# A token-mirror fold for the real two-dimensional transform of a fused attention and mixing kernel

**Trace summary.** One profiled execution on the slowest core, in us unless ns is written; L12 is line 12 of the kernel. 1 busy time (PEld: TensorE's weight loads), 2 busy tenths in 40 slices (PEclk: granted clock), 3 DMA queues, 4 the chain that ended last, 5 costly groups with the idle time before them and its releaser, 6 DMA issues.

```text
span 593.4 us, 8951 instructions
## 1 busy us (share of the span) xinstructions
PE 574.7 (97%) x3551; PEld 482.8 (81%) x3551; DVE 305.6 (52%) x620; ACT 200.3 (34%) x458; POOL 198.1 (33%) x193
## 2 busy tenths in 40 slices
PE   6999998999999999989999999999999999999997
PEld 4767777888888889979998888888888888888886
DVE  6999979967485553997799111132110123111112
ACT  5898855433242323242343432220110120110110
POOL 7899987634233230461015644500000000000000
PEclk9999999999999999999999999999999999999999
DMA  8998011221000020320004333101000001000001
GB/s 194 265 231 257 3 54 53 63 81 35 1 2 0 2 80 9 107 72 0 2 1 142 107 107 85 58 1 71 1 0 1 0 1 45 27 0 1 0 1 71
DMA packets 10441, 33.11 MB, mean 56 GB/s; under 512 B 1424, under 2 KB 2064, under 8 KB 10384
## 3 DMA queue, kind: packets, MB, share of 16 engines
q1 hardware_dynamic: 10080, 32.15, 19.1%
q10 hardware_dynamic: 320, 0.39, 0.2%
HBM read 29.39 MB, written 3.15 MB: 55 GB/s over the span
## 4 chain that ended last, share of the span: by engine, by line
PE 73%; DVE 15%; POOL 5%; issue 3%; DMA 2%; ACT 1%; SPq 1%; DVEq 0%; POOLq 0%
PE banks L1006 71%; DVE e_sb L754 3%; DVE x L797 2%; DVE pt_own L782 1%; POOL x_lo L507 1%; DVE pt_prev L783 1%; DMA q_in<-qT 1%; POOL e_sb L486 1%; DVE x L793 1%; DVE fold_lo L869 1%; POOL x_f L519 1%; PE banks L1094 1%; POOL p_sb L500 1%; DVE bn L908 1%; PE banks L1181 1%
## 5 line engine op out<-in xcount | busy, mean ns | idle before, releaser
L987 DVE SCALAR_TENSOR_TENSOR h_lo<-banks,h_hi 128x512 fp32r<-128x512 f32 x48 | 33.2, 692 | 199.8 <-ACT h_hi L726 199.8
L726 ACT ACTIVATE h_hi<-banks 128x512 fp32r<-128x512 f32 x48 | 28.7, 598 | 212.1 <-PE banks L1006 212.1
L1006 PE MATMUL banks<-w_hi,h_hi 128*128 128x512 f32 x192 | 75.7, 394 | 0.0
L1006 PE MATMUL banks<-un_hi,w_hi 128*128 128x512 f32 x192 | 75.2, 392 | 0.4 <-DVE un_lo L939 0.4
L1006 PE MATMUL banks<-un_lo,w_hi 128*128 128x512 f32 x192 | 75.0, 391 | 0.0
L1006 PE MATMUL banks<-w_lo,h_hi 128*128 128x512 f32 x192 | 74.9, 390 | 0.0
L1006 PE MATMUL banks<-un_hi,w_lo 128*128 128x512 f32 x192 | 74.8, 390 | 0.0
L1006 PE MATMUL banks<-w_hi,h_lo 128*128 128x512 f32 x192 | 74.8, 390 | 0.0
L305 POOL TENSOR_TENSOR w_lo<-stage_mlp,w_hi 128x512 fp32r<-128x512 f32 x32 | 41.2, 1309 | 61.1 <-ACT w_hi L291 61.1
L1006 PE MATMUL banks<-tok_hi,z_hi 128*128 128x512 f32 x192 | 50.3, 343 | 0.8 <-DVE z_lo L847 0.8
L1006 PE MATMUL banks<-tok_lo,z_hi 128*128 128x512 f32 x192 | 50.1, 342 | 0.0
(11 more groups left out here) (136 smaller groups left out, 1193.0 us busy)
## 6 DMA issues: line engine op xcount, KB each, us to landing
stage_mlp<-w SPq DMA_DIRECT2D x16, 512.0 KB, 3.5
v_sb<-v SPq DMA_DIRECT2D x8, 576.0 KB, 21.2
stage<-w_tok SPq DMA_DIRECT2D x6, 768.0 KB, 4.3
out<-u SPq DMA_DIRECT2D x11, 256.0 KB, 2.1
k_in<-kT SPq DMA_DIRECT2D x14, 198.0 KB, 15.1
q_in<-qT SPq DMA_DIRECT2D x14, 192.0 KB, 16.4
stage<-dft_s SPq DMA_DIRECT2D x3, 768.0 KB, 4.4
stage<-w_theta SPq DMA_DIRECT2D x2, 512.0 KB, 12.2
```

The costliest lines, as they stand in the source:

```text
L726: nc.scalar.activation(h_hi[:, g % 3], bank[UP_BANK[g % 3]][:], ACT.Relu).then_inc(hhi_done, 1)
L987: nc.vector.scalar_tensor_tensor(out=h_lo[:, g % 3], in0=bank[UP_BANK[g % 3]][:], scalar=0.0, in1=h_hi[:, g % 3].bitcast(F32), op0=ALU.max ...
L1006: return pe.matmul(o, lhsT, rhs, start=start, stop=stop, skip_group_check=True)
```

**Timings so far.**

- time, median of 3 (lowest to highest): 596.22 us (595.78 to 596.89)
- the profiled execution's own time: 595.1 us
- its span: 593.4 us, granted clock 1.00
- TensorE busy: 574.7 us, 97%
- VectorE, ScalarE, GpSimd busy: 305.6, 200.3, 198.1 us
- stretch 229.00 to 325.00 (channel mixes 0 to 3 and the transform), 96.0 us: VectorE busy: 82.8 us
- stores of the output, issue to landing: 2.1 us
- chain of waits that ended last, share of TensorE: 73% of the span

**Reference program.**

```python
def _moe_ref(x, ...):        # last lines
    u = x + y
    return (u + np.maximum(u @ w_ch, 0.0)).astype(np.float32)

def _moe2_ref(x, w_ch1, w_ch2):
    X = np.fft.fft(x, axis=1)            # 768 tokens
    X = np.fft.fft(X, axis=2)            # 512 features
    mixed = np.real(X).astype(np.float32)
    u = x + mixed
    mu = np.mean(u, axis=-1, keepdims=True)
    var = np.mean((u - mu) ** 2, axis=-1, keepdims=True)
    un = (u - mu) / np.sqrt(var + 1e-06)
    ch = np.maximum(un @ w_ch1, 0.0) @ w_ch2
    return (u + ch).astype(np.float32)
```

**Modification.** The fold moves from features to tokens. `x2` is kept in mirrored order, GpSimd makes sums and differences of the tokens t and 768-t, and the feature transform takes the sums for the cosine spectrum and the differences for the sine spectrum, with one extra single-row part for token 384 (`mid`). Its tables are widened on ScalarE and GpSimd by a copy and a negation. A token tile gives a cosine and a sine part for 128 values of t; their difference belongs to row t and their sum, with the features reversed, to row 768-t, so 6 tiles stand in place of 12, each with 8 transposes, and row 0 of each batch is made apart. GpSimd combines the parts from copies that ScalarE makes; VectorE adds `x2` and takes the statistics. Rows of a tile in direct order fall on descending token numbers and are stored by an indirect scatter from GpSimd, the mirrored ones by an ordinary store. ORDER, the places of the first four normalised tiles and the order of the last products change too.

```diff
-        spec_hi = [at(f"spec_hi{b}", A + b * 2 * SZ_X, [P, 2, NH, D], F32R) for b in range(B)]
-        spec_lo = [at(f"spec_lo{b}", A + b * 2 * SZ_X + SZ_X, [P, 2, NH, D], F32R) for b in range(B)]
+        FREQ = HALF_D + 2
+        spec_hi = [[at(f"spec_hi{b}{cs}", A + b * 2 * SZ_X + cs * 3104, [P, NH, (FREQ, HALF_D)[cs]], F32R)
+                    for cs in range(2)] for b in range(B)]
+        spec_lo = [[at(f"spec_lo{b}{cs}", A + b * 2 * SZ_X + SZ_X + cs * 3104, [P, NH, (FREQ, HALF_D)[cs]], F32R)
+                    for cs in range(2)] for b in range(B)]
+        parts_sb = at("parts_sb", A + 2 * SZ_X + 6208, [P, 2, FREQ + HALF_D])
...
-        fold_hi = [at(f"fold_hi{b}", B0 + 24576 + b * 24576, [P, 2, 2, S], F32R) for b in range(B)]
-        fold_lo = [at(f"fold_lo{b}", B0 + 36864 + b * 24576, [P, 2, 2, S], F32R) for b in range(B)]
+        fold_hi = [at(f"fold_hi{b}", B0 + 24576 + b * 24576, [P, 2, ND, HALF_S], F32R) for b in range(B)]
+        fold_lo = [at(f"fold_lo{b}", B0 + 36864 + b * 24576, [P, 2, ND, HALF_S], F32R) for b in range(B)]
...
+            if chunks[c][0] == "dft_s":
+                table = src[:, 0:4 * HALF_S].rearrange("p (t c i) -> p t c i", t=2, c=2)[:, ::-1, :, HALF_S // 2::-1]
+                to_hi, to_lo = [x[:, c - first["dft_s"]].rearrange("p c (i t) -> p t c i", t=2) for x in (cs_hi, cs_lo)]
+                return [(table, to_hi, to_lo)]
...
-        ORDER = ([("ch", 0), ("ch", 1), ("ch", 2), ("dft_d", 0), ("ch", 3)] + [("dft_s", t) for t in range(NH)]
-                 + [("dft_d", 1)] + [("dft_s", t) for t in range(NH, B * T_B)])
+        ORDER = ([("ch", 0), ("ch", 1), ("ch", 2), ("dft_d", 0), ("ch", 3), ("dft_s", 0), ("dft_s", 1), ("dft_d", 1)]
+                 + [("dft_s", t) for t in range(2, B * NH)])
+        PARTS = 2 * NH + 1
+        DOWN_ORDER = (0, 2, 1, 3)
...
+        UN_AFTER = {2: (0,), 3: (1,), 4: (2, 3)}
...
+        def spec_part(b, i):
+
+            if i == 2 * NH:
+                return bank[6 if b else 0][0:1, 0:FREQ], mid_hi[b][0:1], mid_lo[b][0:1]
+            j, cs = i // 2, i % 2
+            banks_ = ((0, 1), (2, 3), (4, 5)) if b == 0 else ((2, 4), (6, 7), (0, 1))
+            return bank[banks_[j][cs]][:, 0:(FREQ, HALF_D)[cs]], spec_hi[b][cs][:, j], spec_lo[b][cs][:, j]
...
+                b, m = t // T_B, t // 2 % NH
+                if t % 2:
+                    for i, cols in enumerate(out_parts(t)):
+                        sp.wait_ge(o_done, n + 1 + i)
+                        rows = out[b, HALF_S + m * P:HALF_S + (m + 1) * P]
+                        sp.dma_start(rows[:, cols], u2[:, t, cols]).then_inc(o_out, 16)
+            sp.wait_ge(o_out, 16 * (B * NH + 1))
+            sp.wait_ge(o_scattered, 16 * B * NH)
 
...
+
+            def fold(k):
+
+                b, m = k // ND, k % ND
+                pool.wait_ge(x2_done, b * 2 * ND + ND + m + 1)
+                if k >= 2:
+                    pool.wait_ge(foldlo_done, k - 1)
                 else:
                     pool.wait_ge(mixed_mm, B * NS)
-                nc.gpsimd.tensor_tensor(fold_f[:, eo], x2[:, b, 0:2, cols], x2[:, b, 2:4, cols],
-                                        ALU.subtract if eo else ALU.add).then_inc(fold_done, 1)
-
-            for f in range(NF):
-                if f == 0:
-                    pool.wait_ge(d_mm, 2 * B * NH)
-                    pool.wait_ge(specf_done, B * NH)
-                    pool.wait_ge(speclo_done, B * NH)
-                if f == AHEAD:
-                    pool.wait_ge(s_mm, B * T_B)
-                    pool.wait_ge(u2_done, B * T_B)
+                left, right = x2[:, b, m, S - 2:HALF_S - 1:-1], x2[:, b, m, HALF_S - 1:0:-1]
+                to = fold_f[:, k % 2]
+                nc.gpsimd.tensor_tensor(to[:, 0, 1:HALF_S], left, right, ALU.add)
+                nc.gpsimd.tensor_tensor(to[:, 1, 1:HALF_S], left, right, ALU.subtract)
+                nc.gpsimd.tensor_copy(to[:, :, 0], x2[:, b, m, ::1 - S]).then_inc(fold_done, 1)
+
+            def mixed_rows(t):
+
+                pool.wait_ge(spart_done, t + 1)
+                if t >= 2:
+                    pool.wait_ge(u2_done, 2 * (t - 1))
+                c_part, s_part = parts_sb[:, t % 2, 0:HALF_D], parts_sb[:, t % 2, FREQ:FREQ + HALF_D]
+                mx = mixed[:, t % 2]
+                nc.gpsimd.tensor_tensor(mx[:, 0:HALF_D].rearrange("p (i e) -> p i e", e=2), by_freq(c_part),
+                                        by_freq(s_part), ALU.subtract)
+                nc.gpsimd.tensor_tensor(mx[:, D:HALF_D:-1].rearrange("p (i e) -> p i e", e=2), by_freq(c_part),
+                                        by_freq(s_part), ALU.add).then_inc(mixed_step, 1)
+                nc.gpsimd.tensor_copy(mx[:, HALF_D:HALF_D + 1],
+                                      parts_sb[:, t % 2, HALF_D:HALF_D + 1]).then_inc(mixed_done, 1)
+
+            for k in range(B * ND):
+                fold(k)
+            for t in range(B * NH):
+                mixed_rows(t)
+                if t == 2:
+                    pool.wait_ge(d_mm, B * PARTS)
+                if t >= 2:
+                    split_mlp(pool, t - 2)
+            pool.wait_ge(s_mm, B * NH)
+            pool.wait_ge(u2_done, B * T_B)
+            for f in range(AHEAD, NF):
                 split_mlp(pool, f)
+
...
+                if t % 2 == 0:
+                    pool.wait_ge(o_done, n + 1)
+                    nc.gpsimd.indirect_dma_start(
+                        rows, bass.IndirectOffsetOnAxis(ap=token_of[:, t // 2:t // 2 + 1], axis=0),
+                        u2[:, t], None).then_inc(o_scattered, 16)
 
 
...
+            def mirror_table():
+                src = stage[first["dft_d"] % 2][:, 0:4 * HALF_D].rearrange("p (e k c i) -> p e k c i", e=2, k=2, c=2)
+                nc.scalar.copy(cd_hi[:, 2:4, :, 0:P], src[:, 0])
+                nc.scalar.mul(cd_hi[:, 2:4, :, P:HALF_D], src[:, 1], -1.0)
+                nc.scalar.copy(cd_hi[:, 2:4, 0, HALF_D:FREQ], src[:, 0, :, 1, 0:2])
+
+            def round_fold(k):
+                b, m = k // ND, k % ND
+                act.wait_ge(fold_done, k + 1)
+                nc.scalar.copy(fold_hi[b][:, :, m], fold_f[:, k % 2]).then_inc(foldhi_done, 1)
+
+            def round_spec(b, i):
+                act.wait_ge(d_mm, b * PARTS + i + 1)
+                src, hi, _ = spec_part(b, i)
+                nc.scalar.copy(hi, src).then_inc(spechi_done, 1)
+
+            def copy_parts(t):
+                b, m = t // NH, t % NH
+                act.wait_ge(c_mm, t + 1)
+                if t == 0:
+                    act.wait_ge(x2_done, B * 2 * ND)
+                if t >= 2:
+                    act.wait_ge(mixed_done, t - 1)
+                nc.scalar.copy(parts_sb[:, t % 2, 0:FREQ], bank[0][:, 0:FREQ]).then_inc(cpart_done, 1)
+                if m == 0:
+                    act.wait_ge(zero_mm, b + 1)
+                    if b:
+                        act.wait_ge(row_done, 2 * b)
+                    row = bank[7][0:1]
+                    nc.scalar.copy(mixed_zero[0:1, 0:HALF_D].rearrange("p (i e) -> p i e", e=2), by_freq(row[:, 0:HALF_D]))
+                    nc.scalar.copy(mixed_zero[0:1, HALF_D:HALF_D + 1], row[:, HALF_D:HALF_D + 1])
+                    nc.scalar.copy(mixed_zero[0:1, D - 1:HALF_D:-2], row[:, P:HALF_D])
+                    nc.scalar.copy(mixed_zero[0:1, D - 2:HALF_D:-2], row[:, 1:P]).then_inc(zero_done, 1)
+                act.wait_ge(s_mm, t + 1)
+                nc.scalar.copy(parts_sb[:, t % 2, FREQ:FREQ + HALF_D], bank[1][:, 0:HALF_D]).then_inc(spart_done, 1)
...
+            def rest_spec(b, i):
+                dve.wait_ge(spechi_done, b * PARTS + i + 1)
+                src, hi, lo = spec_part(b, i)
+                nc.vector.tensor_tensor(lo, src, hi.bitcast(F32), ALU.subtract).then_inc(speclo_done, 1)
+
+            def sum_rows(t):
+
+                b, m = t // NH, t % NH
                 mx = mixed[:, t % 2]
-
-                nc.vector.tensor_tensor(mx[:, 0:HALF_D].rearrange("p (i e) -> p i e", e=2), cos_v, sine, ALU.subtract)
-                nc.vector.tensor_tensor(mx[:, D:HALF_D:-1].rearrange("p (i e) -> p i e", e=2), cos_v, sine,
-                                        ALU.add).then_inc(mixed_done, 1)
-                if t:
-                    nc.vector.bn_stats(bn[:, t - 1], u2[:, t - 1]).then_inc(bn_done, 1)
                 dve.wait_ge(mixed_done, t + 1)
-
-                nc.vector.tensor_copy(mx[:, 0:HALF_D + 1:HALF_D], cosine[:, 0:HALF_D + 1:HALF_D]).then_inc(edge_done, 1)
-                if t:
-                    dve.wait_ge(bn_done, t)
-                    nc.vector.bn_aggr(meanvar[:, t - 1], bn[:, t - 1]).then_inc(stats_done, 1)
-                dve.wait_ge(edge_done, t + 1)
-                nc.vector.tensor_tensor(u2[:, t], mx[:, 0:D], bank[4 + t % 2][:], ALU.add).then_inc(u2_done, 1)
-                if t == B * T_B - 1:
-                    dve.wait_ge(u2_done, t + 1)
```

(203 more changed lines are left out.)

135 lines of the change are left out of this document (56 added, 79 removed).

**Predicted.** TensorE was taken to bound the kernel from first feature transform to first up projection; -6 - 2 + 3 + 1.5 + 2 = -1.5 us, taken as -3.5, gave 592.7 us, between 588.5 and 598.0.

**Outcome.** Slower: a run takes 0.7% more time than it did.

The changed kernel takes 599.55 us (598.52 to 602.62, 8 runs); the kernel before, on the same chip, 595.82 us (594.50 to 596.89, 8 runs). The ratio is 1.007, 95% interval 1.0048 to 1.0092: 3.7 us slower, where 3.5 us faster was forecast. The profiled execution took 599.5 us, its span is 597.8 us.

A forecast was written before the change was run, and what follows sets the result against it.

The forecast's parts named there:

- TensorE's work: First feature transform to first up projection: token tiles from 30.8 to 22 us, middle row adds 2.9, in all 6 us less.
- The wait ahead of the first feature transform: TensorE's 2.16 us wait for the folded tensor: about 2 us of it goes, as VectorE loses combining and adding work.
- The new waits: TensorE: near 3 us before the second feature transform, 1.5 before the first token tile, some 2 for the last normalised tile.
- The allowance: On the whole sum: -1.5 us taken as -3.5, as part of the wait ends under turned tiles and VectorE has slack.
- No term for the clock: TensorE's stretch: the prediction summed work and waits in us and gave no amount for a lower clock.
- The end: End of kernel: moves little, as scattered tiles come before the last one, which leaves by an ordinary store of 2.1 us.
- The strongest way to the other side: GpSimd's combination 3 us a tile, not 1.6; sums lag at both waits; scatter ends 1 us late: 599 us; slower 0.14.
- a one-row term: Feature transforms: the single middle row adds 12 matmuls to each, 2.9 us together.

**Why the prediction was wrong.**

The main cause: the change takes 5.4 us of work from TensorE but adds 4.9 us of waits in the transform, and behind two of the new waits TensorE ran at half clock, 4.5 us more in the profiled execution; the end, with a scatter that lands last, adds 1.4 us. By medians the clock is worth less: with matmuls put into the waits, so that it stayed up, the kernel took 597.63 us, 1.002 of the kernel before instead of 1.007, 3.0 us less and still not faster.

**TensorE's work, forecast 6 us less: right in sum.** With TensorE kept busy in its waits, so that its clock stayed at 1.00, it worked 62.50 us from the first feature transform to the first up projection. Less 37 extra matmuls of 0.175 us that is 56.0 us; before it was 61.4, so 5.4 us less. The token tiles, with the turning of four normalised tiles among them, fell from 34.6 to 27.4 us, 7.3 us less where the tiles were forecast 8.8 less; the feature transforms grew by 2.4 us instead of 2.9, and the fourth channel mix shrank by 0.5, which the forecast did not have. The one-row matmuls of the middle token are part of what the tiles lack: starts beside them lie 0.20 to 0.23 us apart instead of 0.12.

**The wait ahead of the first feature transform, forecast 2 us less: wrong.** It went, but TensorE waits 2.2 us in the channel mixes ahead of it, three times for VectorE's relu sums, and that stage is shorter by 0.15 us only. In VectorE's queue a split of the folded tensor, 1.76 us beside GpSimd's folds and 0.95 alone, stands just ahead of the sums that end the two longer waits (0.88 and 0.87 us). VectorE's adds of `x2` take 0.56 us alone, 1.00 to 1.07 us beside GpSimd's folds here, and up to 1.34 us in the fourth mix, where the last add is what the new wait of 2.57 us hangs on. The Trainium skill, GPSIMD Engine Reference, Specifications, says that GpSimd's way into SBUF is shared with VectorE, and names VectorE instructions with two SBUF inputs as a case of contention; the add is one, and the trace agrees, by these durations. The kernel before had adds of 1.61 and 1.62 us beside its own folds too, so the contention is not new; that the splits last longer is. No run took the folds away to show it by itself.

**The new waits, forecast 3 + 1.5 + 2 us: right in sum.** They measured 1.55, 2.57 and 3.33 us, 7.45 in all, so each by itself was off. The forecast named a single wait in the kernel before, of 2.16 us; four more stood inside the stretch (0.86, 0.74, 0.37 and 0.43 us), and with them TensorE idled 2.5 us there. Those went away, and 4.9 us are left over.

**The allowance, 2 us taken off the sum (-1.5 to -3.5) because VectorE has slack: wrong.** VectorE did less, 289.0 us instead of 305.6, but in an order that kept the operation TensorE needed behind work that nobody waited for. With four small operations moved ahead of the token sums on VectorE, and nothing else changed, the kernel took 594.98 us, 0.998 of the kernel before (0.9965 to 0.9995); the changed kernel stands at 1.007. That order was worth about 5 us: nearly 3 for the wait of 3.33 us, the rest for the half clock behind it.

**No term for the clock: the largest step that failed.** The forecast had waits cost their own length. In the profiled execution of the changed kernel the granted clock fell from 2.4 to 1.2 GHz for about 3 us behind the wait of 2.57 us and for about 7 us behind the one of 3.33 us. TensorE's busy time in the stretch is 59.9 us instead of 56.0, and the MLP's first matmuls add 0.6: 4.5 us. That is one execution. In another, of a kernel that is equal up to its last stores, a wait of 3.36 us in the same place was followed by full clock, and the stage around it was 2.3 us shorter; and the kernel before itself ran at a mean clock of 0.989 to 1.000, where the changed one had 0.985 to 0.994. Filling the waits with matmuls whose results nobody reads, and leaving all waits in place, brought the kernel from 1.007 to 1.002 of the kernel before, 3.0 us (3.95 in the trace). A wait of nearly 4 us put into the kernel before, at the first up projection, made it 6.6 us slower, and its clock fell too, with 1.6 us more in the matmuls behind the wait. The Trainium skill, TensorE: Matmul & The Clock Gate, What's actually happening, puts it so: "the default state is throttled, and activity releases the throttle." By that rule a wait can cost more than its length, and the traces agree, by the half clock behind the waits of 2.57, 3.33 and 4.06 us; the one of 3.36 us shows that it need not.

**The end, forecast to move little: wrong.** From the last matmul's start to the end it took 5.24 us instead of 3.79. With the last two scatters as ordinary stores (which leaves their rows in the wrong order) it took 4.15, so the scatters are 1.1 us of it in the trace; by medians that run was 0.8 us faster, within the intervals. GpSimd works 0.97 us on each scatter, the second begins 0.30 us after the first is done, and so an earlier tile ends later than the last one.

**The strongest way to the other side, 599 us: the number came out, but only one of its three parts did.** A scatter that ends last was one, and it came, for 1.1 us. Another had GpSimd combine a tile in 3 us; that took 2.2 us and a copy of 0.2 (1.10, 1.13 and 0.22), more than the 1.6 forecast. The third had the sums lag by as much at both waits; but the wait for the second feature transform was 1.55 us, less than forecast, and the longest wait did not hang on the combination, since the reordering removed it with GpSimd's work as it was. The clock was in none of them, so that the number fits is luck.

What stays open: how much of the loss each of the two low-clock stretches carries outside the traces (filling the last wait alone gave 2.5 us, all three 3.0, within the intervals of each other); how often the half clock follows the longest wait, as one execution of each kernel was profiled; and the kernel with both the reordering and ordinary stores at the end was not run.

**What to carry to other kernels.**

Price a new wait of TensorE, where it bounds the kernel, twice: its length, and the matmuls behind it that may run at half clock. In these traces waits of 2.19, 2.57, 3.33 and 4.06 us were followed by half clock and ones of 2.16 and 3.36 us were not, so the second price is a risk and not a sum, and one profile cannot tell it. Work removed from TensorE was paid back by such waits almost in full. After a change that moves work between engines, look at each queue for the operation that TensorE waits for, and move it ahead of the work that has time: that alone turned this change from 0.7% slower to 0.2% faster. A store made by GpSimd belongs to a tile that ends early: at the end it cost 1.1 us here.

**What the hardware showed unexpectedly.**

- The same wait does not always have the same price: before the first feature transform a wait of 2.16 us was followed by a clock of 1.00 in one execution of the kernel before, and one of 2.19 us by 0.50 in another kernel that is equal up to there. The stage took 8.71 and 10.18 us, but the next one, whose own wait went away, gave 1.19 us of it back.
- A longer wait is not always the dearer one: behind 2.57 us the clock fell in each of four traces that have this wait, behind 3.33 us it fell in one, and behind 3.36 us, at the same place of a kernel equal up to its last stores, it did not.
- The waits of 1.55 and 0.6 us in these traces were followed by full clock.
- Between full matmuls, those with one row of weights (1x128) start 0.21 and 0.23 us after the one ahead of them, and the full one behind them 0.20 us later, where a full one of 258 columns starts 0.12 us after its own kind. So a one-row term here is not cheaper than a full one but dearer.
